# Attention of a fused kernel: gate parts added before the second mask, tokens turned before the gate product, and two buffers for the turned tokens

## What was changed

In each odd step the two operations on TensorE change places: `turn_x` comes first, `gate` second. As `gate(j)` then still has to read the tokens of two steps ago while ScalarE may be copying the new ones, xt_sb has two buffers, used in turn, and `turn_x(j)` waits for xt_kept as far as j (the copy of the group before). On VectorE the gate part goes in behind the reciprocal and ahead of the second mask, where it stood behind x_tok; in the last four steps, which have no masks, it stays behind x_tok.

```diff
@@ -214,7 +214,7 @@
                 prob_t = [sb(f"prob_t{i}", [P, 2, 2, P]) for i in range(2)]
                 sink_p = sb("sink_p", [P, 4, SK])
                 sink_t = sb("sink_t", [P, P])
-                xt_sb = sb("xt_sb", [P, 2, P])
+                xt_sb = [sb(f"xt_sb{i}", [P, 2, P]) for i in range(2)]
                 ps_qk = [psum(f"ps_qk{i}", [P, 512]) for i in range(4)]
                 ps_turn = [psum(f"ps_turn{i}", [P, 4, P]) for i in range(2)]
                 ps_pv = [psum(f"ps_pv{i}", [P, 512]) for i in range(2)]
@@ -843,7 +843,7 @@
                     j = x_turned_at(u)
                     if j is not None:
                         act.wait_ge(xt_turned, j + 1)
-                        act.activation(xt_sb[:], ps_xturn, ACT.Copy).then_inc(xt_kept, 1)
+                        act.activation(xt_sb[j % 2][:], ps_xturn, ACT.Copy).then_inc(xt_kept, 1)
                     if u + 2 < UNITS:
                         exponentials(u + 2)
                     if quarter_beside(u) is not None:
@@ -1073,6 +1073,21 @@
 
                     return ps_pv[j % 2][:, 0:2 * PV].rearrange("p (t h d) -> p t h d", t=2, h=2)
 
+                def add_gates(u):
+                    j = gate_at(u)
+                    if j is not None:
+
+                        t, c = place_of(j)
+                        dve.wait_ge(gate_done, j + 1)
+                        part = ps_gate[:, 0:2 * E1].rearrange("p (t e) -> p t e", e=E1)
+                        if c == 0:
+                            dve.tensor_copy(scores[:, t:t + 2, :], part).then_inc(gate_added, 1)
+                        else:
+
+                            dve.wait_ge(gate_added, j - PG + 1)
+                            dve.tensor_tensor(scores[:, t:t + 2, :], scores[:, t:t + 2, :], part,
+                                              ALU.add).then_inc(gate_added, 1)
+
                 mask_constants(1)
                 mask(1, 0)
                 mask(1, 1)
@@ -1097,6 +1112,8 @@
                     if done:
                         dve.wait_ge(inv_ready, 2 * j + 1)
                         dve.reciprocal(invs[j % 2][:], invs[j % 2][:]).then_inc(inv_ready, 1)
+                    if u < UNITS:
+                        add_gates(u)
                     if u + 2 < UNITS:
                         mask(u + 2, 1)
                     if done:
@@ -1106,19 +1123,8 @@
                                           values_of(j)[:, :, :, 0:DH],
                                           invs[j % 2][:].rearrange("p (t h) o -> p t h o", h=2)
                                           .broadcast_to([P, 2, 2, DH]), ALU.mult).then_inc(normalised, 1)
-                    j = gate_at(u)
-                    if j is not None:
-
-                        t, c = place_of(j)
-                        dve.wait_ge(gate_done, j + 1)
-                        part = ps_gate[:, 0:2 * E1].rearrange("p (t e) -> p t e", e=E1)
-                        if c == 0:
-                            dve.tensor_copy(scores[:, t:t + 2, :], part).then_inc(gate_added, 1)
-                        else:
-
-                            dve.wait_ge(gate_added, j - PG + 1)
-                            dve.tensor_tensor(scores[:, t:t + 2, :], scores[:, t:t + 2, :], part,
-                                              ALU.add).then_inc(gate_added, 1)
+                    if u >= UNITS:
+                        add_gates(u)
                     if quarter_beside(u - 2) is not None:
                         lo_quarter(dve, *quarter_beside(u - 2))
                 dve.wait_ge(gate_added, GROUPS)
@@ -1442,6 +1448,8 @@
 
                     t, c = place_of(j)
                     pe.wait_ge(normalised, j + 1)
+                    if j >= 1:
+                        pe.wait_ge(xt_kept, j)
                     pe.wait_ge(turned_a, min(u + 1, UNITS))
                     for i in range(2):
                         last = pe.transpose(ps_xturn[:, i, :], x_tok[:, t + i, c * P:(c + 1) * P], identity[:])
@@ -1456,7 +1464,7 @@
                     if j >= 1:
                         pe.wait_ge(gate_added, j)
                     for i in range(2):
-                        last = pe.matmul(ps_gate[:, i * E1:(i + 1) * E1], xt_sb[:, i, :],
+                        last = pe.matmul(ps_gate[:, i * E1:(i + 1) * E1], xt_sb[j % 2][:, i, :],
                                          wg[:, j // PG % PC, :], start=True, stop=True)
                     last.then_inc(gate_done, 1)
 
@@ -1506,10 +1514,10 @@
                     g = sinks_turned_at(u)
                     if g is not None:
                         turn_sinks(u, g)
+                    if x_turned_at(u) is not None:
+                        turn_x(u, x_turned_at(u))
                     if gate_at(u) is not None:
                         gate(u, gate_at(u))
-                    if x_turned_at(u) is not None:
-                        turn_x(u, x_turned_at(u))
                     if 1 <= u <= UNITS:
                         pv(u - 1)
                     if g is not None:
```

## The program it belongs to

```python
# q, k, v: (2, 8, 768, 64); n_sink 4, window 128
scores = scale * np.matmul(q, k.transpose(0, 1, 3, 2))
keep = is_sink | in_window                  # sinks, or 0 <= query - key < window
scores = np.where(keep, scores, -1e9); scores -= scores.max(-1)
a = np.exp(scores); a = a / (a.sum(-1) + 1e-09)
x = np.matmul(a, v)                         # then tokens x features, (1536, 512)

do_compute = x @ w_skip > 0                 # experts
logits = x @ w_gate                         # w_gate (512, 8)
e_idx = argmax(logits); gate_w = softmax(logits)[e_idx]
out = x + gate_w * (relu(x @ w1[e_idx]) @ w2[e_idx])   # where do_compute, else x

h = out @ w_in                              # dense layer, 512 -> 2048 -> 512
return np.where(h > 0, h, np.exp(np.minimum(h, 0)) - 1) @ w_out
```

## The kernel as it stood

| | us |
|---|---|
| Median of three runs | 553.14 |
| Lowest, highest | 551.63, 553.38 |
| The profiled execution | 552.9 |
| Its span, first to last instruction | 551.1 |
| PE busy in it | 537.2 (97%) |
| VectorE busy | 271.8 (49%) |
| ScalarE busy | 216.2 (39%) |

### One profiled run, no edit

The page is one execution under the profiler, slowest core; times in us unless marked ns, Lnnn a source line. Parts: engine busy times, 40 slices in busy tenths (PEclk is TensorE's granted clock), DMA queues, the critical chain, the costliest instruction groups (busy, mean ns, idle before and its releaser), DMA issues.

```text
span 551.1 us, 9074 instructions
## 1 busy us (share of the span) xinstructions
PE 537.2 (97%) x3312; PEld 463.2 (84%) x3313; DVE 271.8 (49%) x726; ACT 216.2 (39%) x429; POOL 50.5 (9%) x108
## 2 busy tenths in 40 slices
PE   8999999999899999999999999999999999999997
PEld 4777777777489999999989999999999999999996
DVE  7566655554795245446766634333343333433332
ACT  4565655554044244445644423322233222332222
POOL 6000000000111101111120000400004000020000
PEclk9999999999999999999999999999999999999999
DMA  9478787342119659999952000300003000010001
GB/s 194 128 255 300 264 297 260 109 138 77 50 36 346 225 192 348 368 349 352 359 167 77 0 1 0 103 13 1 2 0 114 0 0 0 1 58 0 1 0 59
DMA packets 46957, 72.24 MB, mean 131 GB/s; under 512 B 16452, under 2 KB 16708, under 8 KB 46916
## 3 DMA queue, kind: packets, MB, share of 16 engines
q1 hardware_dynamic: 42018, 61.35, 33.2%
q0 software_dynamic: 2400, 7.87, 4.5%
q10 hardware_dynamic: 2498, 2.51, 1.3%
HBM read 57.56 MB, written 14.16 MB: 130 GB/s over the span
## 4 chain that ended last, share of the span: by engine, by line
PE 94%; DVE 3%; issue 1%; ACT 1%; ACTq 0%; POOL 0%; DVEq 0%; POOLq 0%
PE ps_out L1715 24%; PE ps_g L1379 24%; PE ps_h L1640 12%; PE ps_y L1379 9%; PE ps_pv L1477 7%; PE ps_qk L1400 6%; PE ps_turn L1431 4%; PE ps_turn L1459 2%; PE ps_pv L1489 1%; DVE prob L1045 1%; PE ps_turn L1447 1%; PE ps_x L1582 1%; PE ps_x L1678 1%; PE ps_turn L1439 1%; PE ps_pv L1405 1%
## 5 line engine op out<-in xcount | busy, mean ns | idle before, releaser
L1379 PE MATMUL ps_g<-x_hi,w_hi 128*128 128x384 f32 x252 | 85.1, 338 | 0.0
L1379 PE MATMUL ps_g<-x_lo,w_hi 128*128 128x384 f32 x252 | 84.7, 336 | 0.0
L1379 PE MATMUL ps_g<-x_hi,w_lo 128*128 128x384 f32 x252 | 84.6, 336 | 0.0
L1353 DVE TENSOR_SCALAR g_raw<-g_raw 128x384 f32<-128x384 f32 x64 | 23.1, 361 | 117.4 <-ACT g_raw L956 117.4
L956 ACT ACTIVATE g_raw<-ps_g 128x384 f32<-128x384 f32 x64 | 31.5, 492 | 125.7 <-PE ps_g L1379 123.0
L1715 PE MATMUL ps_out<-w_hi,g_hi 128*128 128x512 f32 x192 | 75.4, 393 | 0.2
L1715 PE MATMUL ps_out<-w_hi,g_lo 128*128 128x512 f32 x192 | 75.5, 393 | 0.0
L1715 PE MATMUL ps_out<-w_lo,g_hi 128*128 128x512 f32 x192 | 75.3, 392 | 0.0
L1640 PEld LDWEIGHTS ps_h<-xg_t,up_w 128*128 128x128 f32 x576 | 65.6, 192 | 1.6 <-ACT xg_t L899 0.9
L1640 PE MATMUL ps_h<-xg_t,up_w 128*128 128x128 f32 x576 | 65.9, 275 | 0.7 <-ACT xg_t L899 0.7
L960 ACT ACTIVATE g_hi<-g_raw 128x384 fp32r<-128x384 f32 x64 | 33.7, 526 | 62.2 <-DVE g_raw L1356 62.2
(11 more groups left out here) (196 smaller groups left out, 721.2 us busy)
## 6 DMA issues: line engine op xcount, KB each, us to landing
raw<-in_moe_w SPq DMA_DIRECT2D x16, 1024.0 KB, 6.4
up_w<-in_moe_w SPq DMA_DIRECT2D x16, 1024.0 KB, 10.5
raw<-in_moe_w_in SPq DMA_DIRECT2D x4, 1024.0 KB, 6.4
raw<-in_moe_w_out SPq DMA_DIRECT2D x4, 1024.0 KB, 6.8
rows<-zeros SPq DMA_DIRECT2D x2, 1792.0 KB, 9.6
v_pad<-in_v SPq DMA_DIRECT2D x16, 192.0 KB, 5.1
rows<-x_tok SPq DMA_DIRECT2D x6, 512.0 KB, 4.5
k_pair<-in_k SPq DMA_DIRECT2D x7, 432.0 KB, 4.6
```

What stands on the lines that cost most here:

```text
L1353: dve.tensor_scalar(g_raw[f % GB][:], g_raw[f % GB][:], 1.0, 1.0, ALU.min, ALU.subtract).then_inc(g_min_done, 1)
L1379: last = pe.matmul(to, w, x, start=start and m == 0, stop=stop and m == 2)
```

## On the chip

Faster: a run takes 0.68% less time than it did.

| | before | after |
|---|---|---|
| Median of 7 runs each, us | 552.04 | 548.35 |
| Lowest, highest | 551.63, 553.38 | 547.36, 551.16 |
| Ratio, 95% interval | | 0.9932 [0.9913, 0.9951] |
| The profiled execution | 552.9 | 551.16 |
| Its span | 551.1 | 549.4 |

What follows compares the result with a forecast made beforehand. TensorE was taken as the bound, with 94% of the chain, waiting in attention for VectorE's add. Terms -2.5 - 0.42 - 0.44 - 0.28 + 0.2 gave -3.4 us, so 549.6, range 548.5 to 552.3.

Steps and rivals of the forecast that it cites:

- Stalls behind steps 7, 25, 31, 37, 43: Attention, pair ends without other load: turn waits for VectorE's add and xt_sb; 0.50 us gained at each, 2.5 together.
- Steps 13 and 19: Pair-end stalls with a quarter of weight splitting on VectorE; gains of 0.14 and 0.28 us, together 0.42.
- Steps 12 and 18, ScalarE's queue: Copy of prob_t waits in ScalarE's queue behind two exponentials and a quarter; gain 0.22 us each, 0.44 together.
- Steps 23, 29, 35, 41: Turn behind a full pv, held by the same add, 0.96 instead of 0.89; gain 0.07 us each, 0.28 together.
- Steps 9 and 10: Step 9's transposes wait about 0.2 us for a late ScalarE copy; step 10 waits anyway; counted 0, bound 0.2.
- The tail: End of attention, where nothing overlaps: last token transposes wait for x_tok, gate and fillers follow later; loss of 0.2 us.
- A: The swap costs on TensorE, by pv's 0.08 or the added wait on xt_kept; 550.8 to 552.5 us; chance 0.22.
- C: Slower than before: VectorE's queue held by the wait for gate in 21 looped steps; 554.8 us; chance 0.05.
- D: The add didn't wait for gate's end and stays in time, or turn has another releaser; 553 us; chance 0.03.
- Rival B: Next wait takes over: mask, exponential or copy of prob_t late by the stall's length; 552 to 554 us; chance 0.10.
- rival E: ScalarE and VectorE queues profit more than counted in steps 10, 13, 19; up to 1 us more, 548.6; chance 0.05.

Runs made afterwards that it cites:

- The kernel with a second quarter: Changed kernel with VectorE's quarter of weight splitting done twice in steps 13 and 19, the extra one into scratch; 549.13 us, ratio 0.9917.
- the version that stays: Changed kernel with last gate product in its old place, GpSimd's memset and iota later, eight more filler products; 547.68 us, ratio 0.9910 to before.

## Looking back

### Why the prediction was right, and where it failed

| term | forecast | in the trace |
|---|---|---|
| Stalls behind steps 7, 25, 31, 37, 43 | -2.50 | -2.56 |
| Steps 13 and 19 | -0.42 | **-1.22** |
| Steps 12 and 18, ScalarE's queue | -0.44 | -0.28 |
| Steps 23, 29, 35, 41 | -0.28 | -0.26 |
| The same in steps 11 and 17, not counted | 0 | -0.13 |
| 0.02 to 0.03 in ten other turns | 0 | -0.26 |
| Steps 9 and 10 | 0 (bound 0.2) | +0.04 |
| The tail | +0.2 | +0.15 |
| Sum | -3.4 | -4.5 |

**The mechanism** was right and is shown: seven stalls at pair ends, each with two holders, neither of which is enough to move alone. The swap costs nothing (its own run), the add had room to spare, and the distance from transposes to pv, 0.64, and its pv of 0.69 are the numbers worked out. One sign came out smaller: VectorE was to wait 0.2 us for gate in front of each add, and in step 25 of after the add starts 0.06 behind the end of the reciprocal (73.32 to 73.38). Rivals A, C and D have nothing left in the traces. Rival B (the next wait takes over) came in one place only, behind step 19, where 0.17 is left of the stall: VectorE, busy until then, starts that step's first mask 0.58 behind the transposes (57.52 against 56.94) and not 0.21, and so the add.

**The step that failed** is the term for steps 13 and 19: 0.42 us was forecast and 1.22 measured. It rests on the sentence "the copy behind it goes at 44.28 instead of 44.42: gain 0.14 of 0.51", and its twin for step 19. The copies were forecast well: 43.60 in after, with the 0.70 that its trace had won by turn 13, is 44.30 on the clock of before, and 59.36 with 1.45 is 60.81 against a forecast of 60.82. But TensorE doesn't wait for them. The pv of step u is that of unit u - 1 and needs only the copies of the step before; what needs those of its own step are turn_sinks and turn_x (ScalarE's copy) and gate (VectorE's), and steps 14 and 20 have none of them. The kernel with a second quarter shows it: VectorE's copy 0.70 later, pv of step 14 at 43.77 as in after. I had given a delay of VectorE to TensorE without asking which instruction of TensorE reads that copy. Step 14 gained its full 0.51, step 20 0.71, together 0.8 more than forecast. The earlier trace rows gave the time of the copy; what was missing was its reader. The prediction had this gain as rival E ("the ScalarE and VectorE queues profit more than I count, up to 1 us more, 548.6") and gave it 0.05.

**Steps 12 and 18** went the other way. In step 12 of after:

```profile
37.83 0.76 PE L1406 MATMUL ps_qk<-k_pair,q_pair 64*128 64x288 f32 x4
...
38.27 0.26 ACT L838 ACTIVATE prob_t<-ps_turn 128x128 f32<-128x128 f32 x1
...
38.63 0.30 PE L1445 MATMUL ps_turn<-identity,sink_p 128*128 128x128 f32 x1
```

The sinks come 0.80 behind qk; before it was 0.91, and 0.69 is the distance without waiting. The queue moved by half of what I took. It is the second mask, late by the add, that takes the rest: the swap alone won 0.26 in each of the two steps, and the kernel with the add behind the second mask 0.28, against 0.14 in after. The bounds of 0 and 0.44 held.

**Step 9** did as written: the transposes wait for ScalarE's late copy.

```profile
29.84 0.36 ACT L838 ACTIVATE prob_t<-ps_turn 128x256 f32<-128x256 f32 x1
...
30.35 0.41 PE L1455 MATMUL ps_turn<-identity,x_tok 128*128 128x128 f32 x2 [0.21 <-ACT prob_t L838]
```

It loses 0.25 and step 10 gives back 0.21.

**The anchor.** 549.6 was set between the profiled execution and the median of three runs, which stands for a before of 553.0. Seven runs of before have a median of 552.04: they lie near 551.7 or 553.2, with one between, and the three had two from above. After's runs sit mostly near 548.35, 4.5 under the profiled execution of before (552.9), as the two traces have it. So against the anchor of 553.0 the sum of -4.5 would have given 548.5, and the miss of 1.25 is nearly all the sum's. From the median of seven, 552.04, it would have given 547.5, and only one run of after is that low. The medians alone don't tell the two sums apart: they differ by 3.7, and the interval [2.7, 4.8] holds 3.4 as well as 4.5. A median over runs of two heaps jumps between them, and the range should have been wider at its lower end by that alone.

### What to carry to other kernels

Find who reads a delayed copy before you charge its delay: in a loop in which the consumer works one unit behind, a late producer may cost nothing (here one quarter of 0.69 us did). Then follow the delay on to what stands behind that copy, for two quarters cost 0.4 a step later. Where a wait has two holders (here an add and a copy), work out both ends and move both, for either alone brings a quarter or less. And compare one mark per step in the two traces, since it gives every term of the sum to 0.01 us where medians of this kernel differ by 0.6 from themselves.

### What the runs showed of the hardware that I had not expected

- TensorE did not follow every release equally fast: in the kernel with the add alone, it started 0.25 behind the end of ScalarE's copy (75.27 to 75.52), but 0.14 behind the end of VectorE's add in the earlier trace rows. Whether the engine or the number of waits in front makes the difference was not tried.
- GpSimd's memset of 0.53 us and iota of 0.79 us stretch a VectorE instruction that starts up to 0.1 ahead of them from 0.28 to 0.69 and from 0.35 to 0.84 (shown by moving them).
- The start seems to depend on when TensorE's clock rises. The trace's record of clock changes begins with its rise, in before at 5.88 us. The forty slices of the page don't show the time ahead of that; the eight bf16 products of 512 columns from 1.00 us on took 0.45 each there, the three in the earlier trace rows 0.27. In the trace of the changed kernel's second profile full clock was granted at 4.64, in the other traces with GpSimd's old order at 5.1 to 6.7. That one trace has VectorE's first bias instruction at 5.33, ahead of GpSimd's memset, with 0.28, and its second turn at 9.40 instead of 10.43. With GpSimd's two instructions out of the way it made no difference: granted at 4.97 in one trace and at 5.59 in the other, both have that turn at 9.55. Likely this is what parts the runs of before at 551.7 from those at 553.0, and the spread of the version that stays, 0.55 us, fits; only one profile fell on the early side, so that is argued and not shown.
- The clock fell to 1.2 GHz once in the token routing in some executions, at 2.8 us a time. With eight more filler products, in pauses that TensorE had anyway, it did in none of ten runs, and they cost nothing that the traces show (15.86 from the last gate product to the experts, with and without them).
